# Convolution products move to ScalarE; GpSimd adds them and takes the low parts

## The diff under test

ScalarE makes the main products of every tile and no longer of the second one alone, each with a tap as the scale; GpSimd adds them, and still multiplies and adds the rest rows. GpSimd also takes the low parts of x, and of y's rest rows, in place of VectorE, and all sums of y's rest rows. At the start GpSimd makes the tap diagonals in place of ScalarE. One half warm-up matmul is dropped, the order of the weights' splits and loads is changed, and the turns of the loop's x take three slots (2, 3, 4), the products slots 4 to 9 and the roundings slots 12 to 14.

```diff
-        FIRST_MAIN_ADDS = [3, 6, 10, 12, 15, 18]
-        FIRST_REST_ADDS = [4, 7, 9, 13, 16, 19]
+        MAIN_ADDS = [3, 6, 10, 12, 15, 18]
         FIRST_SUMS = BATCH + TAPS - 1
-        FIRST_CONV_STEPS = 3 * TAPS - 2
-        CONV_STEPS = 4 * TAPS - 2
-        second_prod = [x_sum_flat] + [t[:, :] for t in gate1] + main_prod + [t[:, 0:TT] for t in stage]
+        REST_ADDS = [4, 7, 9, 13, 16, 19]
+        CONV_STEPS = 3 * TAPS - 2
+        x_prod = [x_sum_flat] + [main_prod[0], main_prod[1], stage[0][:, 0:TT], stage[1][:, 0:TT], main_prod[0], main_prod[1]]
...
-        PREP_FIRST = dict(turn={2: [0], 3: [1, 2]}, hi={13: [0], 14: [1], 15: [2]}, lo={14: [0], 15: [1]})
-        PREP_SECOND = dict(turn={2: [0], 3: [1], 4: [2]}, hi={13: [0], 14: [1], 15: [2]}, lo={14: [0], 15: [1]})
-        PREP = dict(turn={2: [0, 1], 3: [2]}, hi={10: [0], 11: [1], 12: [2]}, lo={12: [0], 13: [1]})
+        PREP_FIRST = dict(turn={2: [0], 3: [1], 4: [2]}, products={4: [0], 5: [1], 7: [2, 3], 9: [4], 10: [5], 11: [6]},
+                          hi={13: [0], 14: [1], 15: [2]})
+        PREP_SECOND = dict(turn={3: [0], 5: [1], 7: [2]}, products={8: [0, 1], 9: [2, 3], 10: [4], 11: [5], 12: [6]},
+                           hi={13: [0], 14: [1], 15: [2]})
+        PREP = dict(turn={2: [0], 3: [1], 4: [2]}, products={4: [0, 1], 5: [2], 6: [3], 7: [4], 8: [5], 9: [6]},
+                    hi={12: [0], 13: [1], 14: [2]})
...
-            def convolve_second(between):
+            def convolve(tile, between=(None, None, None, None)):
+                base = conv_done(tile - 1)
                 def add_main(k):
-                    pool.wait_ge(first_products, k + 1)
+                    pool.wait_ge(products, (tile - 1) * TAPS + k + 1)
                     if k > 1:
-                        pool.wait_ge(conv_step, FIRST_MAIN_ADDS[k - 2])
-                    nc.gpsimd.tensor_tensor(x_sum_flat, x_sum_flat, second_prod[k], ALU.add).then_inc(conv_step, 1)
-                pool.wait_ge(own_n_ready, 1)
-                pool.wait_ge(x_from_dve, 2)
-                pool.wait_ge(x_turn_done, X_TURNS)
+                        pool.wait_ge(conv_step, base + MAIN_ADDS[k - 2])
+                    nc.gpsimd.tensor_tensor(x_sum_flat, x_sum_flat, x_prod[k], ALU.add).then_inc(conv_step, 1)
+                def split_between(at):
+                    if between[at] is not None:
+                        split_weights(between[at])
+                if isinstance(tile, int) and tile == 1:
+                    pool.wait_ge(own_n_ready, 1)
+                    pool.wait_ge(x_from_dve, 2)
+                else:
+                    pool.wait_ge(x_lo_step, (tile - 1) * 2)
+                pool.wait_ge(x_turn_done, tile * X_TURNS)
                 multiply_rest(0).then_inc(conv_step, 1)
...
-                    for n in (between or {}).get(k, ()):
-                        split_weights(n)
+                split_between(3)
+            def split_x(tile, side):
+                hi, lo, rest = x_set[side]
+                pool.wait_ge(x_from_act, tile * 2 + 1)
+                nc.gpsimd.tensor_tensor(lo[:, :], x_sum_flat, hi[:, :].bitcast(FP32), ALU.subtract).then_inc(x_lo_step, 1)
+                pool.wait_ge(x_from_act, tile * 2 + 2)
+                pool.wait_ge(x_lo_step, tile * 2 - 1)
+                nc.gpsimd.tensor_tensor(rest[0:DR, :], x_sum_rest[DR:P, :], rest[DR:P, :].bitcast(FP32), ALU.subtract
+                                        ).then_inc(x_lo_step, 1)
+                pool.wait_ge(x_lo_step, tile * 2)
+            def split_y_rest(tile, side):
+                rest = y_set[side][2]
+                pool.wait_ge(y_from_act, tile * 3 + 3)
+                nc.gpsimd.tensor_tensor(rest[DR:P, :], y_part[0:DR, :], rest[0:DR, :].bitcast(FP32), ALU.subtract
+                                        ).then_inc(y_rest_lo, 1)
+                pool.wait_ge(y_rest_lo, tile + 1)
...
+            pool.wait_ge(sel_ready, 1)
+            pool.wait_ge(tap_step, 4)
+            for k in range(TAPS):
+                nc.gpsimd.tensor_tensor(diags[k], sel[:, :], own_tap(own_e, OWN_REST, k).to_broadcast([P, P]), ALU.mult
+                                        ).then_inc(diag_ready, 1)
...
             split_in(0)
             split_in(1)
+            split_rest(0)
+            split_in(2)
+            split_in(3)
             pool.wait_ge(own_inv_ready, 1)
             nc.gpsimd.tensor_tensor(own_n[:, :, :], own_e[:, :, :],
                                     own_inv[:, :].unsqueeze(2).to_broadcast([P, 2, TAPS]), ALU.mult
                                     ).then_inc(own_n_ready, 1)
-            split_rest(0)
-            split_in(2)
-            split_weights(2)
             split_rest(1)
-            split_in(3)
-            split_weights(3)
-            convolve_second([4, 5, 6, 7])
-            pool.wait_ge(x_from_dve, 4)
+            for n in range(2, 6):
+                split_weights(n)
+            convolve(1, between=(None, None, 6, 7))
+            split_x(1, 1)
             split_weights(8)
             split_weights(9)
             sum_y(0)
-            convolve(2, between={2: [10], 4: [11]})
-            for n in range(12, 16):
-                split_weights(n)
-            def prepare(tile):
-                if sums_on_pool(tile - 1):
-                    sum_y(tile - 1)
+            split_y_rest(0, 0)
+            split_weights(10)
+            convolve(2, between=(11, 12, None, 13))
+            split_x(2, 0)
+            split_weights(14)
+            sum_y(1)
+            split_y_rest(1, 1)
+            split_weights(15)
+            convolve(3)
+            sum_out(0)
+            split_x(3, 1)
+            def prepare(tile, side):
+                sum_y(tile - 1)
+                split_y_rest(tile - 1, 1 - side)
                 convolve(tile + 1)
                 sum_out(tile - 2)
-            for tile in range(2, HEAD_TILES):
-                prepare(tile)
+                split_x(tile + 1, 1 - side)
+            for tile in range(3, HEAD_TILES):
+                prepare(tile, tile % 2)
             with nc.Fori(0, LOOP_PAIRS, engines=(pool.engine,), hint_back_edge=True) as i:
                 for tile, side in loop_tiles(i):
-                    prepare(tile)
-            prepare(TILES - 2)
+                    prepare(tile, side)
+            prepare(TILES - 2, 0)
             for tile in range(TILES - 3, TILES - 1):
                 sum_y(tile + 1)
+                if tile + 1 < TILES - 1:
+                    split_y_rest(tile + 1, (tile + 1) % 2)
                 sum_out(tile)
...
-                pe.wait_ge(x_from_dve, step.tile * 2 + 1)
+                pe.wait_ge(x_lo_step, step.tile * 2 - 1)
                 nc.tensor.matmul(bank, in_hi[0][:, cols], lo[:, :], start=False, stop=False)
-                pe.wait_ge(x_from_dve, step.tile * 2 + 2)
+                pe.wait_ge(x_lo_step, step.tile * 2)
...
+            def wait_for_y(tile):
+                pe.wait_ge(y_from_dve, tile + 1)
+                if isinstance(tile, int) and tile == TILES - 1:
+                    pe.wait_ge(last_y_rest, 1)
+                else:
+                    pe.wait_ge(y_rest_lo, tile + 1)
...
             warm_up(h[1], HALF_TT)
-            warm_up(h[1], HALF_TT)
             run_head(slot)
...
                     act.wait_ge(out_copied, (tile + 1) * 2)
+                    if isinstance(tile, int) and tile == TILES - 2:
+                        act.wait_ge(last_y_rest, 1)
+                    else:
+                        act.wait_ge(y_rest_lo, tile + 2)
                     nc.scalar.activation(out_shift, out_both[DR:P, :], ACT.Copy).then_inc(out_shifted, 1)
...
-            def second_product(k):
+            def multiply_x(tile, k):
                 if k == 0:
-                    act.wait_ge(own_n_ready, 1)
-                    act.wait_ge(first_halo, 1)
-                    act.wait_ge(x_from_dve, 2)
-                    act.wait_ge(x_turn_done, BATCH)
-                if k == 5:
-                    act.wait_ge(wp_ready, 1)
-                if k == 6:
-                    act.wait_ge(wp_ready, 2)
-                nc.scalar.activation(second_prod[k].rearrange("p (b t) -> p b t", b=BATCH),
+                    if isinstance(tile, int) and tile == 1:
+                        act.wait_ge(own_n_ready, 1)
+                        act.wait_ge(first_halo, 1)
+                        act.wait_ge(x_from_dve, 2)
+                    else:
+                        act.wait_ge(x_lo_step, (tile - 1) * 2)
+                    act.wait_ge(x_turn_done, (tile - 1) * X_TURNS + BATCH)
+                if isinstance(tile, int) and tile == 1 and k in (3, 4):
+                    act.wait_ge(wp_ready, k - 2)
+                if k > 4:
+                    act.wait_ge(conv_step, conv_done(tile - 1) + MAIN_ADDS[k - 5])
+                nc.scalar.activation(x_prod[k].rearrange("p (b t) -> p b t", b=BATCH),
```

(126 more changed lines are left out.)

## What the kernel has to compute

```python
w = softmax(weight)                          # (8 heads, 7 taps)
out[b,s,h,g] = sum_k w[h,k] * x_pad[b, s+k, h, g]
x = out.reshape(8192, 192)
h = x @ moe_w_in                             # 192 x 2048
x = where(h >= 1, h, where(h <= -1, 0, (h + 1)**2 / 4)) @ moe_w_out
h = x @ moe2_w_in
return (h / (1 + exp(-1.702 * h))) @ moe2_w_out
```

## The kernel as it stood

| what | us |
|---|---|
| median time | 1143.88 |
| the profiled execution's own time / its span | 1139.14 / 1137.4 |
| TensorE (PE) busy | 1125.2 |
| VectorE (DVE) busy | 837.4 |
| ScalarE (ACT) busy | 715.3 |
| GpSimd (POOL) busy | 457.4 |

### Profiler output for the unedited kernel

How to read it: one execution, slowest core, us unless ns; L and a number is a source line. 1 busy time by engine, 2 the same in 40 slices (tenths; PEclk the granted TensorE clock), 3 DMA queues, 4 the chain that set the end, 5 groups by cost and what they waited for, 6 DMA issues and landing times.

```text
span 1137.4 us, 25941 instructions
## 1 busy us (share of the span) xinstructions
PE 1125.2 (99%) x9624; PEld 979.7 (86%) x9624; DVE 837.4 (74%) x1195; ACT 715.3 (63%) x1265; POOL 457.4 (40%) x469
## 2 busy tenths in 40 slices
PE   9999999999999999999999999999999999999998
PEld 6779899898888989888898888988889898889888
DVE  7887877778777777777777777787777878676643
ACT  7877666665666656666565666656666566665564
POOL 5785823608045090541807227081360804500000
PEclk9999999999999999999999999999999999999999
DMA  6311000000000000000000000000000000000001
GB/s 161 93 35 29 16 15 15 4 13 15 15 15 10 6 15 15 15 15 6 11 16 15 15 12 5 15 15 15 16 6 11 15 16 2 13 4 1 15 6 25
DMA packets 104742, 21.49 MB, mean 19 GB/s; under 512 B 98496, under 2 KB 103360, under 8 KB 104640
## 3 DMA queue, kind: packets, MB, share of 16 engines
q1 hardware_dynamic: 104496, 19.95, 9.0%
q10 hardware_dynamic: 144, 0.03, 0.0%
HBM read 13.66 MB, written 6.29 MB: 18 GB/s over the span
## 4 chain that ended last, share of the span: by engine, by line
PE 87%; DVE 6%; issue 3%; ACT 2%; POOL 2%; DVEq 0%; POOLq 0%
PE acc_all L952 3%; PE acc_all L957 3%; PE acc_all L954 3%; PE h_all L878 3%; PE acc_all L960 3%; PE h_all L887 3%; PE h_all L885 3%; PE h_all L881 3%; PE h_all L883 3%; PE acc_all L949 2%; PE acc_all L936 2%; PE acc_all L934 2%; PE acc_all L928 2%; PE acc_all L924 2%; PE acc_all L922 2%
## 5 line engine op out<-in xcount | busy, mean ns | idle before, releaser
L1559 DVE TENSOR_TENSOR g_lo<-gate,g_hi 128x512 fp32r<-128x512 f32 x232 | 206.8, 891 | 116.9 <-ACT g_hi L1320 113.3
L1343 ACT ACTIVATE g_hi<-h_all 128x512 fp32r<-128x512 f32 x256 | 153.1, 598 | 207.6 <-PE h_all L889 187.9
L1564 DVE TENSOR_TENSOR g_lo<-h_all,g_hi 128x512 fp32r<-128x512 f32 x256 | 176.7, 690 | 102.8 <-ACT h_all L1346 100.8
L1320 ACT ACTIVATE g_hi<-gate 128x512 fp32r<-128x512 f32 x232 | 146.5, 631 | 135.9 <-DVE gate L1553 133.8
L597 POOL TENSOR_TENSOR y_part<-y_part,raw 64x512 f32<-64x512 f32 x14 | 18.0, 1289 | 443.6 <-ACT raw L1369 413.7
L1546 DVE TENSOR_SCALAR clip<-h_all 128x512 f32<-128x512 f32 x255 | 174.7, 685 | 29.4 <-PE h_all L887 28.3
L1301 ACT ACTIVATE clip<-clip,half 128x512 f32<-128x512 f32 x255 | 182.3, 715 | 12.1 <-DVE clip L1546 10.8
L1553 DVE TENSOR_TENSOR gate<-h_all,clip 128x512 f32<-128x512 f32 x232 | 160.5, 692 | 12.0 <-ACT clip L1301 5.8
L1346 ACT ACTIVATE h_all<-h_all 128x512 f32<-128x512 f32 x256 | 152.4, 595 | 0.0
L926 PE MATMUL acc_all<-g_lo,w_down 64*128 64x512 f32 x232 | 91.3, 394 | 2.9 <-DVE g_lo L1559 1.7
L928 PE MATMUL acc_all<-g_lo,w_down 64*128 64x512 f32 x232 | 91.3, 394 | 0.0
(11 more groups left out here) (439 smaller groups left out, 4987.8 us busy)
## 6 DMA issues: line engine op xcount, KB each, us to landing
out_y<-raw SPq DMA_DIRECT2D x180, 32.0 KB, 1.5
x_blocks<-in_x SPq DMA_DIRECT2D x120, 32.0 KB, 1.9
raw<-in_moe_w_out SPq DMA_DIRECT2D x6, 384.0 KB, 3.5
raw<-in_moe_w_in SPq DMA_DIRECT2D x8, 256.0 KB, 4.9
rest_blocks<-in_x SPq DMA_DIRECT2D x60, 32.0 KB, 2.0
raw<-in_moe_w_in SPq DMA_DIRECT2D x3, 512.0 KB, 3.2
stage<-in_moe_w_out SPq DMA_DIRECT2D x2, 384.0 KB, 6.7
raw<-in_moe_w_in SPq DMA_DIRECT2D x4, 128.0 KB, 5.5
```

What stands on the lines that cost most here:

```text
L1320: nc.scalar.activation(g1_hi[step.s % G_RING][:, :], gate1_of(step)[:, :], ACT.Copy).then_inc(g1_hi_ready, 1)
L1343: nc.scalar.activation(gate2_hi(step)[:, :], src, ACT.Gelu_apprx_sigmoid).then_inc(g2_hi_ready, 1)
L1559: nc.vector.tensor_tensor(g1_lo[k][:, :], gate1_of(step)[:, :], g1_hi[k][:, :].bitcast(FP32), ALU.subtract).then_inc(g1_lo_ready, 1)
L1564: nc.vector.tensor_tensor(gate2_lo(step)[:, :], bank2(step)[:, :], gate2_hi(step)[:, :].bitcast(FP32), ALU.subtract).then_inc(g2_lo_ready, 1)
```

## Expected

TensorE was taken as the bound, busy 1125.2 of 1137.4 us. The loop stays within about 1 us and the start can save 2.2, perhaps half given back: 0 to -3, say -2, from 1143.9 to 1142 us; range 1135 to 1149.

## On the chip

The edit cost 0.81% of the run time.

The changed kernel took 1150.87 us, the median of five runs from 1150.01 to 1151.19. Five runs of the kernel before gave 1139.03 to 1146.46, median 1143.88. The medians differ by 0.6%; the ratio on record, which is not that of the medians, is 1.0081, with a 95% interval of 1.0053 to 1.0110. The change makes the kernel slower by 0.8%, and the time lies above the forecast range of 1135 to 1149.

The account below looks back on a forecast made before the run.

Parts of the forecast that it names:

- TensorE sets the end: From 290 to 500 us TensorE is busy 209.65 of 210 us at full clock, other engines well below it.
- The room in slot 8: In the loop, one ScalarE product of some 0.6 us fits beside slot 8's two output copies, about 4.3 us together.
- None of this ends a TensorE wait: In the loop, work moved between ScalarE, GpSimd and VectorE ends no TensorE wait; the loop stays within about 1 us.
- The strongest way to slower: ScalarE's products delay its rounding, above all in slot 8; TensorE waits about 1 us in 12 tiles: 1156 us; over 1% slower: 0.07.
- The reading that TensorE's waits are small: From 290 to 500 us, named data waits are about 1 us once or half five times; whole-span idle is 12.2 us.
- The 2 us from the first 80 us: At the start, the new split order can remove 2.2 us of TensorE idling and waits for two weights' low parts.

## Afterwards

### Why the prediction was wrong

The forecast was 1142 us, between 1135 and 1149, with a 7% chance of slower by over 1%; the kernel took 1150.87, slower by 0.8% and outside the range. It counted from the median of 1143.88 us; the profiled execution of the kernel before, whose span the comparisons below use, took 1139.14, so the loss to be explained, 11.7 us, is larger than the 7.0 between the medians.

In what follows, a slot is one of the 16 steps of a tile; the gate is what the first MLP's activation gives, ScalarE rounds it to its high part, VectorE subtracts the low part g_lo, and TensorE's down projection takes both.

- **TensorE sets the end: right.** The granted clock stayed at 1.00 in the stretches compared, and the matmuls are the same but for half a warm-up matmul. Of the 11.7 us between the spans, 11.6 are longer intervals between TensorE's slots.
- **The room in slot 8 (ScalarE is busy 2.7 us of a mean slot of 4.35, so one product fits beside the two output copies): the step that failed.** The sum of durations does fit: with the product put ahead of the output copy, still in slot 8, the kernel took 1135.27 us. What counted was the place in ScalarE's order. The copy waits 1.45 us for TensorE's last down projection; this idle time stands ahead of the copy and can't be used by what stands behind it. Behind it the product put off the gate's rounding by 0.61 us. The slack was only 0.4 us: before, g_lo ended at 496.43 us, and TensorE took it at 496.85.
- **"None of this ends a TensorE wait": wrong twice.** The product delays the rounding on which TensorE then waits, and it releases GpSimd's addition at the moment when VectorE takes g_lo, the one large subtraction of that slot whose two inputs both lie in SBUF. It takes 1.44 us there and 0.69 with GpSimd idle. With the addition held back until g_lo was done, the slot fell from 5.45 to 4.71 us; so of 1.11 us, 0.74 went with the collision, and 0.37 was left by the product's own delay.
- **The main cause of the slowdown** is therefore one product, placed behind a waiting copy, with the addition that it releases: it makes one slot of each tile 5.45 us instead of 4.34. With this product moved to the next slot (and the last one a slot further) and everything else as changed, the span falls from 1149.1 to 1134.1 us, below the 1137.4 of the kernel before.
- **The strongest way to slower (the products delay ScalarE's rounding, above all in slot 8) named the right slot and a part of the mechanism, at a too low chance.** It did not name the collision that the product sets off. It gave 1 us in each of 12 tiles, 1156 us. Measured were 1.23 us a tile in two slots (1.11 + 0.12), against 0.40 us a tile won in another, which the forecast did not see. That the total stayed nearer to the range than 1156 us is owed to this gain. The trace of before gave reason for more than 7%: there the copy already waits 1.46 us directly ahead of the rounding.
- **The reading that TensorE's waits are small and that its idle 12.2 us are all that could be won took the rows too literally.** Before, the listed wait for g_lo, 1.7 us in five, stood for 0.40 us or more in each of 12 tiles, about 5 us. The rest is hidden in busy time: the matmuls that take g_lo show a mean of 394 ns where others take 387. The changed kernel's listed 7.3 us stand for some 1.2 us a tile in the same way.
- **The 2 us from the first 80 us did not come.** The wait of 1.1 us for the low part of the weights of the rest rows is gone, and one of 1.2 us for a rounding of the gate. But the waits for another weight's low part grew from 1.1 to 2.2 us in all, and the first MLP's first matmul starts 0.68 us later (14.14 for 13.46); the first slot of both MLPs ends at 73.75 us instead of 73.69. Tile 1 then costs 1.7 us more, in slots where ScalarE has two products and two weight roundings ahead of the gate's rounding; that this is the reason was not tried.

The Trainium skill, page "SBUF — State Buffer", section "Who interferes with whom", states that a VectorE instruction with two SBUF inputs contends with a GpSimd instruction that reads SBUF, while one with at most one SBUF input (outside its two-port modes) does not. The trace agrees: g_lo from the gate takes 0.69 us alone and 1.44 beside an addition; the second MLP's g_lo, which reads one input from PSUM, takes 0.64 to 0.69 us in all its 256 records of the changed kernel, also in the 59 that ran beside a GpSimd operation for over 0.3 us (0.67 to 0.69).

The Trainium skill, page "Perfetto Trace Analysis", section "Optimizing Scalar/DVE Operations", names a saturated VectorE as the case for moving work to ScalarE or GpSimd. VectorE was busy 837.4 of 1137.4 us here, so this was not that case, and the move of the products cost or gained by the place of one of them: a span of 1149.1 us or of 1134.1.

### What to carry to other kernels

Price an added operation by its place in the engine's order, not by the engine's busy share: list what stands in front of it and what waits behind it, and put it ahead of an operation that already waits, if its wait is long enough (here 1.45 us for a product of 0.71), and not between that one and a link of the critical chain. Ask also what the added operation releases, and whether that collides with the next link. When an engine pipelines, judge it by the interval between repeats of one instruction; here its busy share and listed waits hid half or more of a small stall that recurs.

### What the runs showed of the hardware

In these traces a collision of GpSimd with a VectorE subtraction of two SBUF inputs delays whichever comes second. With the addition started 0.39 us ahead (501.16 to 502.45), g_lo ended at 502.99, 0.54 us behind the addition's end; GpSimd's next operation, an addition of 128x256 that takes 0.74 us when it runs undisturbed, took 1.18 and ended 0.59 us behind g_lo. This is regular: in the changed kernel's trace 84 such g_lo start while an addition of 128x512 runs, and 80 of them end 0.54 to 0.56 us behind that addition, whether they start 0.39 or 1.09 us after it; the 84 with no GpSimd instruction beside them take 0.68 to 0.69 us. Holding one addition back did not remove the collision but moved it to the next slot, where g_lo took 1.57 us.
